# Attention over channels and two MLPs: other chunk sizes and another order of products in the score stage

## What was changed

The chunks become 1, 1, five of 2, six of 4, and the held 4, 4, 3. The first three loads of q are issued by ScalarE's queue instead of the first two; 8 warming products stand before chunk 0 instead of 10, and the three idle products behind chunk 0 are gone. TensorE starts a chunk's first two gram products when k's remainder and q's leading part are there, and waits for q's remainder only before the first rest products; in a tile both gram products come before the rest products. VectorE adds the squares of the last two chunks behind the last remainders. In the held chunks, the first half's rest of the first four held tiles stands behind that chunk's gram products, all others of the first half behind the last gram product, and the q sums' product (L947) behind these. ScalarE takes the roots for q before it copies the first half of the score.

```diff
-    FIRST = [1, 2, 2, 2, 2]
-    FINAL = [CH, CH, 2]
+    FIRST = [1, 1, 2, 2, 2, 2, 2]
+    FINAL = [CH, CH, 3]
...
-    WARM = 10
-    FILLERS = (3,)
-    BY_ACT = 2
-    WIN_AT = len(FIRST) + 1
+    WARM = 8
+    BY_ACT = 3
+    WIN_AT = len(FIRST)
     HELD = len(FINAL)
+    ADDED_FROM = 0
...
-            act.wait_ge(k_sq_ready, 1)
-            nc.scalar.activation(score[:, 0, :], S_HIGH[0], ACT.Copy).then_inc(high_copied, 1)
             act.wait_ge(q_sq_ready, 1)
             nc.scalar.activation(q_norms[:, :], Q_SQ[:, 0:2 * CT].rearrange(
                 "p (m x) -> p x m", x=2)[:, 0], ACT.Sqrt).then_inc(q_norms_ready, 1)
+            act.wait_ge(k_sq_ready, 1)
+            nc.scalar.activation(score[:, 0, :], S_HIGH[0], ACT.Copy).then_inc(high_copied, 1)
...
+            for c in range(CHUNKS):
+                chunk(c, chunk_tokens[c])
+                if ADDED_FROM <= c < CHUNKS - 2:
+                    add_squares(c, chunk_tokens[c])
+            add_squares(CHUNKS - 2, CH)
+            dve.wait_ge(sums_updated, CHUNKS - 1 - ADDED_FROM)
+            dve.wait_ge(squared, CHUNKS)
+            step(nc.vector.tensor_tensor(total[:, 0:last_tiles, :], total[:, 0:last_tiles, :],
+                                         q_sq[(CHUNKS - 1) % SQUARES][:, 0:last_tiles, :], ALU.add))
+            dve.wait_ge(tau_loaded, 16)
+            nc.vector.reciprocal(inv_tau[:, :], tau_t[:, :]).then_inc(inv_tau_ready, 1)
+            after()
+            step(nc.vector.tensor_tensor(total[:, 0:2, :], total[:, 0:2, :], total[:, 2:4, :],
+                                         ALU.add))
+            after()
+            nc.vector.tensor_tensor(total[:, 0, :], total[:, 0, :], total[:, 1, :],
+                                    ALU.add).then_inc(totals_ready, 1)
...
             for c, n in enumerate(chunk_tokens[0:CHUNKS - HELD]):
-                if c == 0:
-                    pe.wait_ge(pair_cut, 1)
-                else:
-                    pe.wait_ge(chunk_cut, c + 1)
+                pe.wait_ge(pair_cut, c + 1)
+                if c:
+                    pe.wait_ge(q_hi_ready, c)
                 for t in range(n):
-                    with_gram(c, t, 0, False)
-                    if c == 0:
-                        with_gram(c, t, 1, False)
-                        pe.wait_ge(chunk_cut, 1)
-                    last = score_rest(c, t, 0, False)
-                    if c:
-                        with_gram(c, t, 1, False)
-                    last = score_rest(c, t, 1, False)
+                    for m in range(CT):
+                        with_gram(c, t, m, False)
+                    if t == 0:
+                        pe.wait_ge(chunk_cut, c + 1)
+                    for m in range(CT):
+                        last = score_rest(c, t, m, False)
                 last.then_inc(chunk_used, 1)
-                if c < len(FILLERS):
-                    keep_busy(FILLERS[c], ones)
...
-            for c in held:
-                pe.wait_ge(chunk_cut, c + 1)
-                for t in range(chunk_tokens[c]):
-                    for m in range(CT):
-                        last = with_gram(c, t, m, c == CHUNKS - 1 and t == chunk_tokens[c] - 1)
-            last.then_inc(gram_done, 1)
...
-            rest(0, tiles[0:3], False)
+            for c in held:
+                pe.wait_ge(chunk_cut, c + 1)
+                for t in range(chunk_tokens[c]):
+                    for m in range(CT):
+                        last = with_gram(c, t, m, c == CHUNKS - 1 and t == chunk_tokens[c] - 1)
+                if c == CHUNKS - 1:
+                    last.then_inc(gram_done, 1)
+                elif c == held[0]:
+                    rest(0, tiles[0:CH], False)
+            rest(0, tiles[CH:], True)
             pe.wait_ge(consts_ready, 6)
             pe.wait_ge(totals_ready, 1)
             totals = q_sq[(CHUNKS - 2) % SQUARES]
...
             last.then_inc(q_sq_ready, 1)
-            rest(0, tiles[3:], True)
+            rest(1, tiles[0:5], False)
             pe.wait_ge(q_diag_ready, CT)
             pe.wait_ge(high_copied, 1)
...
-            rest(1, tiles[0:len(tiles) - 3], False)
+            rest(1, tiles[5:len(tiles) - 2], False)
             transpose_e(0)
-            rest(1, tiles[len(tiles) - 3:], True)
+            rest(1, tiles[len(tiles) - 2:], True)
```

More of the change, by code:

```diff
@@ L219, in attention_mlp_mlp @@
         sums_zero = sem("sums_zero")
-        sums_halved = sem("sums_halved")
         win_hi_ready = sem("win_hi_ready")
@@ L651, in _ @@
             total = q_sq[(CHUNKS - 2) % SQUARES]
-            assert chunk_tokens[CHUNKS - 2] == CH and chunk_tokens[CHUNKS - 1] == 2
+            last_tiles = chunk_tokens[CHUNKS - 1]
+            assert chunk_tokens[CHUNKS - 2] == CH
             def chunk(c, n):
@@ L660, in chunk @@
                 dve.wait_ge(k_hi_ready, c + 1)
-                cut_k = nc.vector.tensor_tensor(
+                nc.vector.tensor_tensor(
                     k_part(part, n, 1), split_channels(tiles_of(k_raw, c)),
-                    k_part(part, n, 0).bitcast(F32), ALU.subtract)
-                if c == 0:
-                    cut_k.then_inc(pair_cut, 1)
-                else:
+                    k_part(part, n, 0).bitcast(F32), ALU.subtract).then_inc(pair_cut, 1)
+                if c:
                     dve.wait_ge(q_hi_ready, c)
@@ L670, in chunk, with add_squares @@
                     .then_inc(chunk_cut, 1)
-                if c == 0:
+            def add_squares(c, n):
+                if c == ADDED_FROM:
                     dve.wait_ge(sums_zero, 1)
                 else:
[L674 to L693, removed]
@@ L695, in _ @@
-            for c, n in enumerate(chunk_tokens):
-                chunk(c, n)
+                    dve.wait_ge(sums_updated, c - ADDED_FROM)
+                dve.wait_ge(squared, c + 1)
+                out = total if c == CHUNKS - 2 else sums
+                nc.vector.tensor_tensor(out[:, 0:n, :], sums[:, 0:n, :],
+                                        q_sq[c % SQUARES][:, 0:n, :], ALU.add)\
+                    .then_inc(sums_updated, 1)
+            for c in range(CHUNKS):
+                chunk(c, chunk_tokens[c])
+                if ADDED_FROM <= c < CHUNKS - 2:
+                    add_squares(c, chunk_tokens[c])
@@ L902, in _ @@
             for c, n in enumerate(chunk_tokens[0:CHUNKS - HELD]):
-                if c == 0:
-                    pe.wait_ge(pair_cut, 1)
-                else:
-                    pe.wait_ge(chunk_cut, c + 1)
+                pe.wait_ge(pair_cut, c + 1)
+                if c:
+                    pe.wait_ge(q_hi_ready, c)
                 for t in range(n):
-                    with_gram(c, t, 0, False)
-                    if c == 0:
-                        with_gram(c, t, 1, False)
-                        pe.wait_ge(chunk_cut, 1)
-                    last = score_rest(c, t, 0, False)
-                    if c:
-                        with_gram(c, t, 1, False)
-                    last = score_rest(c, t, 1, False)
+                    for m in range(CT):
[4 more added lines that the diff above has]
+                        last = score_rest(c, t, m, False)
                 last.then_inc(chunk_used, 1)
-                if c < len(FILLERS):
-                    keep_busy(FILLERS[c], ones)
             held = list(range(CHUNKS - HELD, CHUNKS))
-            for c in held:
-                pe.wait_ge(chunk_cut, c + 1)
-                for t in range(chunk_tokens[c]):
-                    for m in range(CT):
-                        last = with_gram(c, t, m, c == CHUNKS - 1 and t == chunk_tokens[c] - 1)
-            last.then_inc(gram_done, 1)
+            tiles = [(c, t) for c in held for t in range(chunk_tokens[c])]
             def rest(m, tiles, done):
@@ L939, in transpose_e @@
                 last.then_inc(e_transposed, 1)
-            tiles = [(c, t) for c in held for t in range(chunk_tokens[c])]
-            rest(0, tiles[0:3], False)
+            for c in held:
[8 more added lines that the diff above has]
+            rest(0, tiles[CH:], True)
             pe.wait_ge(consts_ready, 6)
```

## The computation

```python
# q, k, v: (1, 6016, 256); x = attention output as (6016, 256)
qn = q / (np.linalg.norm(q, axis=1, keepdims=True) + 1e-06)   # norms over the tokens
kn = k / (np.linalg.norm(k, axis=1, keepdims=True) + 1e-06)
s = kn.transpose(0, 2, 1) @ qn / tau                          # 256 x 256
s = s - s.max(-1, keepdims=True)
a = np.exp(s)
a /= a.sum(-1, keepdims=True) + 1e-09
x = v @ a
h = x @ w_in                                                  # 256 -> 2048
x = (h * np.clip(h + 3.0, 0.0, 6.0) / 6.0) @ w_out            # 2048 -> 256
g = x @ w_gate                                                # 256 -> 1536
out = (g * (1.0 / (1.0 + np.exp(-g))) * (x @ w_val)) @ w_out2 # 1536 -> 256
```

## Baseline

| | before |
|---|---|
| median of three runs | 1157.94 us |
| the profiled execution's own time | 1158.03 us |
| its span in the trace | 1156.2 us |
| TensorE busy | 1151.5 us (100% of the span) |
| VectorE busy | 571.3 us (49%) |
| ScalarE busy | 497.2 us (43%) |
| granted TensorE clock | 1.0 |
| TensorE, share of the chain that ended last | 98% |

### One profiled run, no edit

The page is one execution under the profiler, slowest core; times in us unless marked ns, Lnnn a source line. Parts: engine busy times, 40 slices in busy tenths (PEclk is TensorE's granted clock), DMA queues, the critical chain, the costliest instruction groups (busy, mean ns, idle before and its releaser), DMA issues.

```text
span 1156.2 us, 14488 instructions
## 1 busy us (share of the span) xinstructions
PE 1151.5 (100%) x5298; PEld 968.9 (84%) x5298; DVE 571.3 (49%) x851; ACT 497.2 (43%) x824; POOL 46.2 (4%) x44
## 2 busy tenths in 40 slices
PE   9999999999999999999999999999999999999998
PEld 8888888888888888888888888888888888888998
DVE  8966345445435535535534544543553553553443
ACT  8876334334424424424433433442442442443342
POOL 0264100000000000000000000000000000000000
PEclk9999999999999999999999999999999999999999
DMA  9930000000001001001000000000100100000000
GB/s 365 328 98 3 1 19 19 1 18 18 0 0 36 0 0 36 0 0 36 0 0 18 18 0 18 18 0 0 36 0 0 32 0 0 19 1 1 19 1 14
DMA packets 58393, 33.90 MB, mean 29 GB/s; under 512 B 49024, under 2 KB 53248, under 8 KB 58368
## 3 DMA queue, kind: packets, MB, share of 16 engines
q1 hardware_dynamic: 57856, 32.97, 9.2%
q10 hardware_dynamic: 512, 0.59, 0.1%
HBM read 27.39 MB, written 6.16 MB: 29 GB/s over the span
## 4 chain that ended last, share of the span: by engine, by line
PE 98%; DVE 1%; DMA 0%; issue 0%; ACT 0%; SPq 0%; DVEq 0%
PE ps L1000 55%; PE pair L1034 22%; PE y L1034 16%; PE ps L890 2%; PE ps L896 1%; PE ps L898 1%; PE y L1090 1%; PE y L981 0%; PE pair L981 0%; DMA k_raw<-in_k 0%; PE pair L1090 0%; DVE parts L661 0%; DVE pair L680 0%; DVE parts L668 0%; PE ps L1113 0%; PE pair L1071 0%
## 5 line engine op out<-in xcount | busy, mean ns | idle before, releaser
L587 ACT ACTIVATE act_hi<-act_full 128x512 fp32r<-128x512 f32 (+1 forms) x336 | 209.4, 623 | 348.3 <-DVE act_full L812 204.2
L789 DVE TENSOR_TENSOR act_lo<-act_full,act_hi 128x512 fp32r<-128x512 f32 (+1 forms) x336 | 232.6, 692 | 232.4 <-ACT act_hi L587 232.4
L812 DVE TENSOR_TENSOR act_full<-factor,ps 128x512 f32<-128x512 f32 (+1 forms) x144 | 97.4, 676 | 227.6 <-PE ps L1000 226.2
L800 DVE SCALAR_TENSOR_TENSOR act_full<-factor,ps 128x512 f32<-128x512 f32 (+1 forms) x192 | 129.4, 674 | 103.0 <-ACT factor L568 101.9
L568 ACT ACTIVATE factor<-ps 128x512 f32<-128x512 f32 (+1 forms) x192 | 113.1, 589 | 140.6 <-PE ps L1000 140.5
L1000 PE MATMUL ps<-vt_hi,eff_hi 128*128 128x512 f32 (+1 forms) x384 | 147.7, 385 | 0.0
L1000 PE MATMUL ps<-vt_hi,eff_lo 128*128 128x512 f32 (+1 forms) x384 | 147.7, 385 | 0.0
L578 ACT ACTIVATE factor<-ps 128x512 f32<-128x512 f32 (+1 forms) x144 | 84.6, 588 | 142.9 <-PE ps L1000 141.5
L1000 PE MATMUL ps<-vt_lo,eff_hi 128*128 128x512 f32 (+1 forms) x384 | 145.7, 384 | 0.0
L1034 PE MATMUL pair<-act_hi,mid_hi 128*128 128x512 f32 (+1 forms) x378 | 145.6, 385 | 0.0
L1034 PE MATMUL pair<-act_hi,mid_lo 128*128 128x512 f32 (+1 forms) x378 | 145.6, 385 | 0.0
(11 more groups left out here) (152 smaller groups left out, 1342.5 us busy)
## 6 DMA issues: line engine op xcount, KB each, us to landing
out<-y_nat SPq DMA_DIRECT2D x45, 128.0 KB, 2.1
v_nat<-in_v SPq DMA_DIRECT2D x44, 128.0 KB, 2.4
k_raw<-in_k SPq DMA_DIRECT2D x9, 512.0 KB, 8.2
q_raw<-in_q SPq DMA_DIRECT2D x9, 512.0 KB, 9.0
win_raw<-in_moe_w_in SPq DMA_DIRECT2D x8, 256.0 KB, 9.2
mid_raw<-in_moe_w_out SPq DMA_DIRECT2D x4, 512.0 KB, 6.4
gate_raw<-in_moe_w_gate SPq DMA_DIRECT2D x2, 768.0 KB, 7.2
val_raw<-in_moe_w_val SPq DMA_DIRECT2D x2, 768.0 KB, 5.1
```

The lines of the kernel that those rows point to most:

```text
L587: nc.scalar.activation(act_hi[:, slot, 0:w], act_full[t % 2][:, 0:w], ACT.Copy)\
L789: nc.vector.tensor_tensor(act_lo[:, slot, 0:w], act_full[t % 2][:, 0:w], act_hi[:, slot, 0:w].bitcast(F32), ALU.subtract)\
L800: nc.vector.scalar_tensor_tensor(act_full[t % 2][:, 0:w], factor[:, 0:w], 1.0, H[bank_of(b)][:, 0:w], ALU.min, ALU.mult)\
L812: nc.vector.tensor_tensor(act_full[t % 2][:, 0:w], factor[:, 0:w], H[bank_of(b + 1)][:, 0:w], ALU.mult)\
```

## Expected

TensorE, nearly always busy in the score stage, could win only gaps: about 0.85 us ahead in the opening, yet folds about 0.35 us later through the end, all later work shifting with them. Forecast 1158.2 us, range 1157.2 to 1158.9.

## Timing with the edit

Run time stayed within half a per cent, up by 0.24%.

The changed kernel takes 1160.86 us (median of 13 runs, 1159.9 to 1161.5) against 1157.96 us (13 runs): ratio 1.0024, 95% interval 1.0017 to 1.0032. It is 2.9 us slower. The profiled execution took 1160.48 us, its span is 1158.7 us, 2.5 us longer than before.

A forecast was written before the change was run, and what follows sets the result against it.

The forecast's parts named there:

- the opening: Start of the score stage: removing idle products (0.83 us) and a wait (0.51 us) should put TensorE about 0.85 us ahead.
- 0.85 us ahead at the first chunk of four: TensorE's forecast lead from the opening, reaching that chunk with 12 tiles done instead of 9.
- the terms beside it: Opening: idle products 0.83 us, wait 0.51 us, VectorE 0.6 to 0.9 us earlier, k's remainder 0.47 us against q's 1.21 us.
- The first half: Opening: a chunk 1 of one tile lets VectorE begin it 0.6 to 0.9 us before 6.01 us.
- The second half: Opening: after chunk 1, five chunks of two follow at VectorE's pace; TensorE comes about 0.85 us ahead.
- The end: End of the score stage: q sums' product about 0.65 us later, chain about 0.3 us shorter, folds about 0.35 us later.
- seven tiles of rest ahead of the q sums' product: End of score stage: 1.65 us of rest products before that product, where three tiles (0.6 us) stood.
- its sum: End: last gram product 0.4 us earlier, then seven rests for three; q sums' product about 0.65 us later than 47.13 us.
- the chain behind it: Norms to transposes after the q sums' product: about 0.3 us shorter, as the row maximum no longer waits 0.41 us for TensorE.
- a wait before the transposes: End of score stage: TensorE's 0.85 us becomes a wait of about 1 us there, which was 0.22 us.
- the rival that the product is not the chain's limit: End: q sums' product does not limit the chain, the whole 0.85 us reaches the folds, time 1157.1 us; no chance given.
- The risk named for fewer warming products: Opening: fewer warming products leave the first tiles at a lower clock, some us more; called a smaller risk, no chance given.

## Afterwards

### Why the prediction was wrong

The change was forecast at 1158.2 us, no difference clear of 0.2%, with 1158.9 us as the upper bound; it took 1160.86 us, 2.9 us more than the 1157.96 us of the kernel before.

**The main cause.** Chunk 2's k lands at 8.0 us instead of 6.2 us. It is needed earlier than before, because chunk 1 is now one tile, and it arrives later, because the change also has ScalarE's queue load chunk 2's q beside it. TensorE stands 2.2 us before chunk 2. With only that load of q put back on SyncE's queue, k landed at 6.45 us, the wait was 0.8 us, and the kernel took 1159.02 us: 1.84 of the 2.9 us. The other 1.06 us go with the new end, which by itself costs 1.3 us.

**The step that failed: the opening.** The prediction let VectorE go straight from chunk 1 to five chunks of two at its own pace, and put TensorE 0.85 us ahead at the first chunk of four. That takes the loads for granted, and the 0.85 us is not added up from the terms beside it. The first half was about right: VectorE began chunk 1 at 5.42 us instead of 6.01, 0.59 us earlier where 0.6 to 0.9 were forecast. The second half was not: VectorE then stood 2.19 us for the cast, and the cast 2.47 us for the load. The page of the kernel before showed a DMA share of 9 tenths in its first slices, and the diff moves a load from one queue to another; the prediction gave neither a price. VectorE, which set the pace of the opening, never made up for that stand: TensorE came to the rest products of the first chunk of four at 20.13 us. With the lead of the prediction it would have been there at 18.05 us, without any lead at 18.90 us. So it was 1.23 us behind where 0.85 us ahead was forecast, 2.08 us in all. With the load put back it was there at 18.60 us, 0.30 us ahead.

**Why the load was late.** Two things act together. On ScalarE's queue the load of q shares the transfers with the load of k that is needed first: from 4 to 6 us 0.22 MB went through that queue and 0.29 MB through SyncE's; with the load put back, SyncE's queue moved 0.55 MB in that stretch. The Trainium skill ("DMA: Bandwidth & Descriptors", section "Issuing engines are not separate DMA queues") says that loads issued by several engines run on the same DMA engines and interleave, and that spreading them saves only the time to issue. The trace agrees: both queues moved bytes in the same stretch. That the load needed first comes later by it, 6.3 us from issue to landing instead of 4.8, is what the runs add. Besides, with a chunk 1 of one tile the transfers were slow in that stretch in all four kernels that had it (253, 274, 303 and 226 GB/s) and not in the four with two tiles (367, 383, 340 and 380 GB/s). With chunk 1 of two tiles and q's load left on ScalarE's queue, chunk 2's k was there when ScalarE was free (cast at 6.61 us), and the kernel took 1159.64 us. What makes the transfers slower behind two small chunks was not settled. It was not want of work, since by 4.05 us the changed kernel had issued loads of 2048 KB and moved 0.58 MB; the traces give no share of the single DMA engines.

**The end: about right in size, for a TensorE that comes late.** The prediction said that seven tiles of rest ahead of the q sums' product would start it later (at 47.78 us by its sum), that the chain behind it would shorten by about 0.3 us, and that TensorE's lead would turn into a wait before the transposes. Moved by the 2.08 us that the opening was off, its sum gives 49.9 us for the product, and the changed kernel started it at 49.85 us; with the load put back the opening was off by 0.55 us, which gives 48.3 us, and 48.33 us was measured. The transposes followed after 4.18 us instead of 4.41, and TensorE waited 0.7 us before them, so the rival that the product is not the chain's limit is not borne out. What went wrong for the change as it stands lies in the opening. The end does cost time: the sum has it at 0.35 us only because the lead of 0.85 us is set against it, and without a lead the sum stands at 1.2 us. The kernel before with the end of the change alone took 1159.26 us, 1.3 us slower, with a wait of 0.98 us before the transposes.

**What the prediction left out at the end.** The seven rests are not the only bound: the product also reads VectorE's totals, so a lead of TensorE counts only as far as VectorE's totals come earlier too. With the sums of the last two chunks behind the last remainders, VectorE asks for the last chunk's k sooner and stands 0.64 us for ScalarE's cast of it, and its totals come late: they end at 49.66 us in the changed kernel (46.91 us before), 0.19 us ahead of the product. With chunk 1 of two tiles and q's load left on ScalarE's queue, TensorE was 0.70 us ahead at the first chunk of four, and yet the product started at 48.82 us, 0.14 us behind the totals, where the prediction's sum with that lead gives 47.9 us; the kernel took 1159.64 us. With the load put back and the held products in the old order, the sums left behind, the product waited 1.02 us for the totals, and the kernel took 1159.97 us, 0.95 us more than with the load put back alone. So with the sums in their new place the old order wins nothing; the new order with the sums in their old place was not run. With the opening alone, that load of q on SyncE's queue, the kernel took 1158.66 us, 0.7 us more than before, not clear of noise, and not less. The parts don't add up one by one: the end alone costs 1.3 us and the opening alone 0.7 us, the two together with the load put back 1.06 us. Each of these has an interval of about 1 us to either side, and no run shows why they don't add up.

**The clock.** The risk named for fewer warming products did not show. The rows list a granted clock of 1.00 (2.4 GHz) in both kernels from 0 to 5 us and in every stretch read up to 1140 us. In both kernels the warming products took about 0.23 us a row (16 rows in 3.78 us, 20 in 4.64 us before), though six of the same behind chunk 0 took 0.14 us each in the kernel before; no row shows why the first ones are slower. From chunk 0's rest products on, products start 0.12 us apart in both, in the changed kernel from 5.64 us, before from 5.98 us. A tile took 0.93 us in both (10.63 to 11.56 us, before 10.30 to 11.23 us).

### What to carry to other kernels

When a stage is opened with smaller chunks, the second and third loads have to be priced like the engines' work: read from issue to landing in the trace, and see which load the next chunk will wait for and what shares the DMA engines with it. When the transfers are full, try the load that isn't needed yet behind the one that is, on the same queue, and not beside it on another: here that was worth 1.84 us with a one-tile chunk 1, and 0.4 us, not clear of noise, with two tiles. A product that starts a long chain (norms, diagonal, maximum, exponential) can be worth more at an early place than the waits that filler work ahead of it hides, as the 1.3 us for the new end alone show; move it together with the sums that it needs, since moved alone it waited 1.02 us for them. And a lead of one engine that is set against a known loss needs its own sum, and counts only as far as the other inputs of the next product come earlier too: with chunk 1 of two tiles TensorE had 0.70 us of lead and lost it to VectorE's totals.

### What was not expected of the hardware

Behind two loads of 128 KB for chunk 1, instead of two of 256 KB, the next loads moved at 226 to 303 GB/s between 4 and 6 us, in four kernels, instead of 340 to 383 GB/s, in four others, with a DMA share of 0.71 to 0.90 instead of 0.98 to 1.04. One load of 256 KB that was merely moved to the other queue then held back another one by 1.5 us (4.77 to 6.31 us from issue to landing), although both are needed for the same chunk. These landings are of one profiled execution each, and the same opening loads scatter: chunk 2's k landed at 6.0 to 6.7 us in three kernels with the one-tile chunk 1 and q's load on SyncE's queue, and at 6.3 and 7.4 us in two with a two-tile chunk 1 and that load on ScalarE's. So the 1.84 us of the runs' times carry the finding, and the 1.5 us show where it arises.
